# Loading two transform tables in thirds, later, and copying the values ahead of splitting the tables

### Which function is being tuned?

```python
# q, k, v: (4 batches, 8 heads, 576 positions, 64) fp32
scores = q @ k^T / 8, kept where 0 <= pos_q - pos_k < 64, else -1e9
x = softmax(scores) @ v                    # -> (4, 576, 512)
u = x + real(fft(fft(x, axis=1), axis=2))  # both transforms
un = (u - mean(u)) / sqrt(var(u) + 1e-6)
x = u + relu(un @ w_ch1) @ w_ch2           # 512 -> 2048 -> 512
# second mixer: over positions, then over channels
u = x + (relu(x^T @ w_tok1) @ w_tok2)^T    # 576 -> 256 -> 576
out = u + relu(u @ w_ch1') @ w_ch2'        # 512 -> 1536 -> 512
```

### What does the change do?

The sequence table is no longer loaded in one piece ahead of the loop over the tiles, but in three pieces behind the loads that the loop issues at n = 1, 2 and 3; the channel table goes out in three pieces at n = 4, 5 and 6 instead of one at n = 1, and the small index table `mirror` at n = 7. Each piece has a semaphore of its own. GpSimd does the value copies of all five tiles of batch 0 first, without the wait that held the copies to the splits, and then splits the three parts of the sequence table, each when it has landed; the parts of the channel table likewise, later.

```diff
--- before.py
+++ after.py
@@ -192,8 +192,8 @@
         warm_set = sem("warm_set")
         tok_cleared = sem("tok_cleared")
         passed = sem("passed")
-        seq_in = sem("seq_in")
-        ch_in = sem("ch_in")
+        seq_in = [sem(f"seq_in{j}") for j in range(KT)]
+        ch_in = [sem(f"ch_in{c}") for c in range(FT)]
         w1_in = [sem(f"w1_in{n}") for n in range(4)]
         w2_split = sem("w2_split")
         w2_in = [sem(f"w2_in{n}") for n in range(4)]
@@ -374,6 +374,12 @@
                     sp.dma_start(v_in[i][at:at + rows, :, 0:D],
                                  v[b, :, lo:lo + rows, :].rearrange("h s d -> s h d")).then_inc(v_set[t], 16)
 
+            def load_seq(j):
+                sp.dma_start(seq_raw[:, j, :, :], dft_seq_d[:, j, :, :]).then_inc(seq_in[j], 16)
+
+            def load_ch(c):
+                sp.dma_start(ch_raw[:, c, :], dft_ch_d[:, c, :]).then_inc(ch_in[c], 16)
+
             def store_u(b, j):
                 sp.wait_ge(u_ready, KT * b + j + 1)
                 for at, rows in ((0, P),) if j < 2 else ((0, 64), (64, 1)):
@@ -399,7 +405,6 @@
             load_qk(6)
             load_v(3)
             load_qk(7)
-            sp.dma_start(seq_raw[:, :, :, :], dft_seq_d).then_inc(seq_in, 16)
             for n in range(TILES):
                 b, t = divmod(n, NT)
                 if b >= 2 and t in (1, 2, 3):
@@ -410,9 +415,12 @@
                     load_v(n + 3)
                 if n == 0:
                     load_v(4)
-                if n == 1:
+                if 1 <= n < 1 + KT:
+                    load_seq(n - 1)
+                if 4 <= n < 4 + FT:
+                    load_ch(n - 4)
+                if n == 7:
                     sp.dma_start(mirror[:, :, :], mirror_d).then_inc(mirror_set, 16)
-                    sp.dma_start(ch_raw[:, :, :], dft_ch_d).then_inc(ch_in, 16)
                 if n == 9:
                     load_w1(sp, w1a, NF1 // 4, 0)
                 if n == 13:
@@ -592,7 +600,6 @@
 
                 b, t = divmod(n, NT)
                 v_loaded(pool, b, t)
-                need(pool, tables_ready, n - 2)
                 for i, at, lo, rows in V_HALVES[t]:
                     src = v_in[i - 1 if at else i + 1]
                     pool.tensor_copy(v_in[i][at:at + rows, :, 0:D], src[at:at + rows, :, 0:D]).then_inc(v_copied, 1)
@@ -600,10 +607,9 @@
 
             for t in range(NT):
                 copy_v(t)
-                if t >= 2:
-                    if t == 2:
-                        pool.wait_ge(seq_in, 16)
-                    split(seq_raw[:, t - 2, :, :], seqh[:, t - 2, :, :], seql[:, t - 2, :, :], tables_ready)
+            for j in range(KT):
+                pool.wait_ge(seq_in[j], 16)
+                split(seq_raw[:, j, :, :], seqh[:, j, :, :], seql[:, j, :, :], tables_ready)
             for n in range(TILES):
                 b, t = divmod(n, NT)
                 if t == 0 and b >= 1:
@@ -628,8 +634,8 @@
                     fold_end(b)
                     even(b, 1)
                 if n == NT:
-                    pool.wait_ge(ch_in, 16)
                     for c in range(FT):
+                        pool.wait_ge(ch_in[c], 16)
                         split(ch_raw[:, c, :], chh[:, c, :], chl[:, c, :], tables_ready)
                     pool.wait_ge(mirror_set, 16)
             add_dft(LAST - 1, 0)
```

### Where does the old version spend its time?

One profiled execution on the slowest core, in us unless ns is written; L12 is line 12 of the kernel. 1 busy time (PEld: TensorE's weight loads), 2 busy tenths in 40 slices (PEclk: granted clock), 3 DMA queues, 4 the chain that ended last, 5 costly groups with the idle time before them and its releaser, 6 DMA issues.

```text
span 938.2 us, 14528 instructions
## 1 busy us (share of the span) xinstructions
PE 915.2 (98%) x5778; PEld 819.1 (87%) x5778; DVE 332.2 (35%) x590; ACT 231.5 (25%) x537; POOL 177.8 (19%) x200
## 2 busy tenths in 40 slices
PE   7789999999999999999999999999999999999998
PEld 6678878889999999999999998889899999999997
DVE  5878796354222222222232223451212222221212
ACT  4677763232111111111121112311112111111110
POOL 1546568484000000000000783000000000000000
PEclk9999999999999999999999999999999999999999
DMA  9999635221100101001002444860010201010000
GB/s 201 225 190 217 158 114 186 97 99 39 65 1 34 35 1 37 32 1 63 5 1 96 132 158 140 275 204 30 1 68 1 67 0 67 0 67 1 34 1 34
DMA packets 109422, 74.45 MB, mean 79 GB/s; under 512 B 71920, under 2 KB 86960, under 8 KB 109364
## 3 DMA queue, kind: packets, MB, share of 16 engines
q1 hardware_dynamic: 108724, 71.54, 27.4%
q0 software_dynamic: 640, 2.10, 0.6%
HBM read 54.74 MB, written 18.88 MB: 78 GB/s over the span
## 4 chain that ended last, share of the span: by engine, by line
PE 94%; DVE 1%; SPq 1%; issue 1%; DMA 1%; ACT 0%; ACTq 0%; DVEq 0%
PE ps L682 29%; PE ps L684 28%; PE ps L683 28%; PE ps L778 2%; PE ps L751 2%; PE ps L763 2%; PE ps L727 2%; PE ps L707 2%; SPq L364 1%; DMA k_in<-in_k 1%; DVE unl L1340 0%; DVE un L1324 0%; DVE ub L1458 0%; SPq L374 0%; ACT pT L1034 0%
## 5 line engine op out<-in xcount | busy, mean ns | idle before, releaser
L1431 DVE SCALAR_TENSOR_TENSOR hl<-ps,hh 128x384 fp32r<-128x384 f32 x168 | 93.6, 557 | 426.2 <-ACT hh L1144 426.1
L682 PE MATMUL ps<-unh,w1h 128*128 128x384 f32 x672 | 229.3, 341 | 0.7 <-DVE unl L1340 0.5
L684 PE MATMUL ps<-unh,w1l 128*128 128x384 f32 x672 | 226.3, 337 | 0.0
L683 PE MATMUL ps<-unl,w1h 128*128 128x384 f32 x672 | 225.7, 336 | 0.0
L1144 ACT ACTIVATE hh<-ps 128x384 fp32r<-128x384 f32 x168 | 82.7, 492 | 516.6 <-PE ps L684 516.6
L684 PE MATMUL ps<-w2h,hl 128*128 128x512 f32 x504 | 199.3, 395 | 0.0
L683 PE MATMUL ps<-w2l,hh 128*128 128x512 f32 x504 | 198.9, 395 | 0.0
L682 PE MATMUL ps<-w2h,hh 128*128 128x512 f32 x504 | 195.9, 389 | 0.0
L682 PEld LDWEIGHTS ps<-unh,w1h 128*128 128x128 f32 x672 | 126.3, 188 | 7.2 <-issue 1.0
L683 PEld LDWEIGHTS ps<-unl,w1h 128*128 128x128 f32 x672 | 126.3, 188 | 5.0
L684 PEld LDWEIGHTS ps<-unh,w1l 128*128 128x128 f32 x672 | 126.1, 188 | 0.0
(11 more groups left out here) (127 smaller groups left out, 906.4 us busy)
## 6 DMA issues: line engine op xcount, KB each, us to landing
w_raw<-in_moe_w_ch SPq DMA_DIRECT2D x56, 256.0 KB, 3.9
xt<-x_out SPq DMA_DIRECT2D x20, 256.0 KB, 3.3
ub<-u_mid SPq DMA_DIRECT2D x6, 768.0 KB, 4.6
x_out<-ub SPq DMA_DIRECT2D x6, 768.0 KB, 3.5
q_in<-in_q SPq DMA_DIRECT2D x16, 256.0 KB, 4.7
k_in<-in_k SPq DMA_DIRECT2D x16, 256.0 KB, 5.3
v_in<-in_v SPq DMA_DIRECT2D x16, 256.0 KB, 4.9
yd<-x_out SPq DMA_DIRECT2D x16, 256.0 KB, 4.1
```

The lines of the kernel that those rows point to most:

```text
L682: mm(out_, lhs[0], rhs[0], start=first, stop=False)
L683: mm(out_, lhs[0], rhs[1], start=False, stop=False)
L684: return mm(out_, lhs[1], rhs[0], start=False, stop=last)
L1431: nc.vector.scalar_tensor_tensor(hl_[:, j % 2, :], ps[:, j % 2, 0:BLK], 0.0, hh_[:, j % 2, :].bitcast(F32), ALU.max, ALU.subtract)\
```

### How long did it take before?

| what | us |
|---|---|
| median of 3 runs | 942.18 (939.93 to 942.42) |
| the profiled execution | 940.0 |
| its span | 938.2 |
| TensorE matmul busy | 915.2 (98%) |
| VectorE busy | 332.2 (35%) |
| ScalarE busy | 231.5 (25%) |
| GpSimd busy | 177.8 (19%) |

### What happened to the run time?

Change in run time: +0.54%.

The changed kernel takes 946.23 us (median of 6 runs, 945.43 to 947.23) against 941.58 us (939.93 to 942.42, 6 runs) before: a ratio of 1.0054, 95% interval 1.0043 to 1.0064. It is slower by 4.65 us. The profiled execution took 946.31 us, its span is 944.5 us; the one of before had 938.2 us. The profiled execution of before was among the quickest of its six runs, so the two traces lie 6.3 us apart where the medians lie 4.65 us apart. The bytes moved are the same (74.45 MB) and so is matmul's busy time, 915.1 us against 915.2. So TensorE did the same work and stood still for longer.

What follows compares the result with a forecast made beforehand. Through attention TensorE, in program order, was taken as the bound. The last third at 45 us, split to 47.7, folds to about 54.1, made ScalarE 1.2 us late, passed to the end: 943.2 us, between 939.3 and 947.0.

Steps and rivals of the forecast that it cites:

- within 0.3%: Outcome for the whole kernel's time: changed by no more than 0.3% either way, chance 0.56; faster had 0.17, slower 0.27.
- The forecast sum: Before the sequence transform: third lands at 45 us, split to 47.7, folds end about 54.1, ScalarE starts 1.2 us late.
- a still later third: Alternative at GpSimd's last sequence third: landing at 49 us, everything behind slips by 5 us, kernel 947.5 us.
- the forecast's own chain: Just before 55 us: GpSimd fold, ScalarE rounding, VectorE remainder, TensorE's product; last fold's delay makes ScalarE 1.2 us late.
- the first of the sequence transform: TensorE product just before 55 us, claimed to close the chain of fold, rounding and remainder.
- The byte count: Sequence loads: about 9.3 MB through the last third, at 201 and 225 GB/s, landed at about 44 us; 45 taken.
- TensorE's 2.46 us gap at 39.71 us: Issue time in the middle of a group of TensorE products, 2.46 us; less traffic may shorten it.
- the chain would absorb the gain: Before the sequence transform: most of any saving from the 2.46 us at 39.71 us would be absorbed.
- The channel table came in time: Channel table, loaded later, needed at 72.65 us: claimed still to arrive in time.
- pass its delay on to the end: TensorE from the sequence transform on: ScalarE's 1.2 us late start carries through to the kernel's end.

### Why was the prediction right about the range and wrong about the wait?

**The main cause.** The last third of the sequence table lands late, and GpSimd waits for it before folds that need no table. Loading the thirds behind the tiles' loads let GpSimd split the last third only at 47.17 us, and the first fold of batch 0, the end fold, moved from 41.30 to 49.47 us. ScalarE waited 11.07 us for that fold (2.11 before). Only then did it copy the queries of tile 9 out of the bank of PSUM into which TensorE transposes that tile's keys, though these queries had been ready since 39.41 us. TensorE stood for 10.35 us. It had been 3.84 us ahead, and came out 5.68 us behind. With the end fold alone put ahead of that wait, the loads as late as ever, the kernel took 942.02 us instead of 946.23; with all three folds ahead 940.62 us, against 941.57 before.

**The time and the direction.** 943.2 us was forecast, with a range from 939.3 to 947.0; it took 946.23. The forecast named the engines (late third, late folds, ScalarE, TensorE) but called "within 0.3%" the likeliest, and it became slower by 0.54%. The forecast sum had 1.2 us of loss (its own figures, 54.1 less 53.00, give 1.1); 4.65 were measured. That the time still fell inside the range is partly luck: the range reached up for a still later third (at 49 us, priced at 947.5), while the third landed at 47.1 and the loss came by another wait. With the measured end of the last fold, 55.39 us, the forecast's own chain would give 55.39 less 53.00, or 2.4 us of loss.

**The step that failed: which fold the loss hangs on.** The forecast had the last even fold end at 54.1 us instead of 48.93, past the 53.00 at which ScalarE had rounded it before, and so ScalarE start late. It held everything ahead of that rounding in its place, and did not ask who waits for the first fold. The last fold never set the loss: in the changed kernel it ended at 55.39 us and ScalarE came to it only at 59.52, because ScalarE and TensorE had been held up much earlier. It was the end fold that held them. ScalarE was already waiting for it before, for 2.11 us, so that every microsecond that it came later was passed to ScalarE's next instruction, the query copy. Behind that copy TensorE had 2.45 us to spare: the copy came 7.98 us later and TensorE 5.68. (The product that the forecast called the first of the sequence transform, at 54.89 us before, is not its first: the transform began at 51.97, with the parts whose folds had been rounded earlier.)

**What the even folds cost.** No run shows that the even folds, when late, cost time. With the end fold alone ahead of the wait the kernel took 1.4 us more than with all three folds ahead (942.02 and 940.62 us). In the traces that difference comes from TensorE, which began the keys of tile 9 0.47 us later and then ran longer at the lower clock (a granted clock of 0.50 from 50 to 52 us, against 1.00), and not from a wait for an even fold. Why its clock stayed low longer is open.

**A term that was mis-sized: when the third lands.** The byte count gave 44 us and 45 was taken; it was 47.1. The count took the loads as one stream at the rates of the kernel before. But SyncE issued the third only at 42.31 us, behind value loads that took 4.20 us to issue, and the third took 4.80 us from there. That put the folds 1 to 2 us further back than the sum.

**Terms that held.** TensorE's 2.46 us gap at 39.71 us went, and TensorE was 3.84 us ahead at tile 5. That less traffic closed the gap, as the forecast had it, is not shown: in those 2.46 us the DMA moved 141 GB/s before and 210 in the changed kernel. That the chain would absorb the gain was right: a wait for an absolute time takes any lead away, and 10.35 us of waiting left 5.68 us of loss. The channel table came in time, as forecast: its last third was split at 66.50 us and its first product started at 78.71. And TensorE did pass its delay on to the end (the table below).

**What the rest of the change did not do.** With the value copies put ahead of the splits and all loads as before, the kernel took 939.86 us (ratio 0.9989, 0.9974 to 1.0003), no measurable difference. With the sequence thirds issued ahead of the loop and the channel thirds still late it took 938.81 us (ratio 0.9975, 0.9964 to 0.9985): neither the smaller transfers nor the late channel table cost anything. Why that kernel is a little faster than before was not traced to a cause.

**The delay is passed on whole.** In five of the six kernels the span after the start of the scores of tile 8 (the first scores behind the product that the forecast's chain ended in) is 882.7 to 883.0 us:

| kernel | start of tile 8's scores, us | span, us | difference |
|---|---|---|---|
| before | 55.53 | 938.2 | 882.7 |
| the change | 61.59 | 944.5 | 882.9 |
| value copies ahead of the splits, loads as before | 55.40 | 938.1 | 882.7 |
| sequence thirds ahead of the loop | 54.25 | 937.0 | 882.8 |
| all folds ahead of the last third | 55.95 | 940.2 | 884.3 |
| end fold alone ahead of the last third | 57.34 | 940.3 | 883.0 |

The fifth, with all folds ahead, lost about 1.5 us just behind that point, where its trace shows a granted clock of 0.50 from 58 to 60 us.

### What carries over to other kernels?

A load that is moved later is to be followed past its own reader: everything that stands behind its wait in the waiting engine's program is delayed, whether it needs the data or not, and so are the engines that wait for that. Work out the slack of the first instruction behind the wait, not only of the last. Here the last fold had about 4 us to spare and the first had none at ScalarE, which already sat idle for it, with 2.45 us more at TensorE behind that. Where work that needs no table can go ahead of the wait for the table, the late load may cost nothing: here the kernel with the three folds ahead of it took 940.62 us, against 941.57 before.

### What did the runs show of the hardware that was not expected?

Idle time was paid for once more in TensorE's clock. The lines below are stretches of the changed kernel: length, then busy time and count of TensorE's products, its weight loads, VectorE, ScalarE and GpSimd, then the granted clock, the DMA share and GB/s:

```profile
38.00:42.00 4.00, 3.56 (x76) 2.96 (x75) 3.90 (x7) 1.96 (x7) 1.48 (x2) 1.00 1.16 225
42.00:46.00 4.00, 0.00 (x0) 0.00 (x0) 1.94 (x4) 0.00 (x0) 0.78 (x1) 1.00 1.03 207
46.00:50.00 4.00, 0.00 (x0) 0.00 (x0) 0.00 (x0) 0.00 (x0) 2.75 (x3) 0.53 1.11 198
...
54.00:56.00 2.00, 2.00 (x15) 1.39 (x12) 0.89 (x1) 2.00 (x7) 1.87 (x3) 0.50 1.00 199
56.00:58.00 2.00, 2.00 (x39) 1.88 (x39) 1.97 (x3) 0.61 (x2) 1.28 (x1) 0.87 1.22 200
```

The clock went from 2.4 to 1.2 GHz while TensorE stood from 41.7 to 52.1 us and stayed there until after 56 us: 16 score products took 1.97 us instead of 1.10, and the four query transposes behind them 1.12 instead of 0.66 (in the kernel before the same two groups ran at 47.31 and 48.34 us). Most of those 1.3 us fell into waits that came anyway, since TensorE's lag grew only from 5.68 to 6.06 us by the scores of tile 8.

VectorE was faster where GpSimd sat idle. The subtraction in `odd` (128x255, both operands in SBUF) began at 39.97 us in the kernel before, while GpSimd worked on the last third, and took 1.65 us; in the changed kernel, with GpSimd waiting for its load, it took 0.42 us:

```profile
39.97 1.65 DVE L1258 TENSOR_TENSOR eo<-eo 128x255 f32<-128x255 f32 x1
```

```profile
39.01 0.42 DVE L1264 TENSOR_TENSOR eo<-eo 128x255 f32<-128x255 f32 x1
```

The Trainium skill, page "SBUF — State Buffer", section "Who interferes with whom", says that a VectorE instruction with two inputs in SBUF contends with a GpSimd instruction that reads SBUF. These two rows agree with it: 1.65 us beside a subtraction of GpSimd that reads SBUF, 0.42 beside none. The time saved did not help here, since VectorE too then waited for the end fold.
